# Low parts of the fixed weights on TensorE and ScalarE within round 0's search, state decay on ScalarE

## The chip, the cores and the metric

One NeuronCore of a Trainium2 chip runs the kernel. Its engines work side by side and meet through semaphores: TensorE (PE in the profile; PEld is its weight load), VectorE (DVE), ScalarE (ACT), GpSimd (POOL) and SyncE (SP), which issues most of the transfers. The time is device microseconds of one execution; a figure given for a kernel is the median of three runs.

## The reference

Three stages follow each other, all in fp32:

```python
# 1. gated linear attention: B=4, H=8, S=768, head size 48
for t in range(S):
    state = alpha[:, :, t, :, None] * state + k_t outer v_t
    y[:, :, t] = q_t @ state
x = y as 3072 tokens x 384
# 2. greedy mixture of experts: 8 experts, 384 tokens each
logits = x @ w_gate
#    all (token, expert) pairs in falling order of logit; a token goes to the first
#    expert with room left
out[mask] = relu(x[mask] @ w1[e]) @ w2[e]        # 384 -> 1024 -> 384
# 3. one more layer for all tokens, with squared relu
h = x @ w_in; r = max(h, 0); y = (r * r) @ w_out   # 384 -> 2048 -> 384
```

## The kernel before

**Precision.** A product that has to be near fp32 is made of three fast fp32r products: high part by high part, high by low, low by high. The high part of a matrix is its rounding to fp32r, the low part what the rounding leaves. So each weight matrix is needed twice in SBUF. The weights of stage 3, w_in and w_out, are the same for all tokens; they are called the fixed weights here and lie in SBUF as `wi_hi`, `wi_lo`, `wo_hi`, `wo_lo`. They come in twelve pieces of 128 x 1024 (`PC_FIX`), through three slots of the tile `raw`: a load by SP (`load_fixed`, L351), the high part by ScalarE (`high_fixed`, L515: a copy that rounds), the low part by GpSimd (`low_fixed`, L440: raw minus high). One piece is due at every second chunk of the attention (`FIX_AT`, L309); a slot is loaded again when both parts of its last piece are made.

**Attention.** The sequence is cut into chunks of 128 steps, six to a batch, four batches, so 24 chunks. All heads of a chunk are worked on together, in four pairs. For a chunk VectorE makes two scans over alpha (`rest`, L620, backwards: the decay from a step to the chunk's end; `fwd`, L628: its counterpart from the start), GpSimd scales k by `rest` and q by `fwd` (L430, L426), TensorE multiplies k with q (L930) to the scores, VectorE masks them into `probs` (L635), and TensorE adds two products into one bank: state by q (L942) and v by `probs` (L960). ScalarE copies the result to `x_col` (L525), from which TensorE makes rows (L911, stored to HBM) and the gate's logits (L917). Between chunks the state moves on: TensorE turns k around (L936), ScalarE copies it (`k_rows`, L542), TensorE makes k by v (L950), VectorE adds it to the state (`add_kv`, L646 in a batch's first chunk, L648 later) into `state_t`, and GpSimd multiplies `state_t` with the decay of the next chunk (`next_state`, L432), which gives the `state` that L942 of the next chunk reads. The last chunk of a batch has none of this.

Each engine works through its own instructions in the order in which they are written. VectorE's step c is: first scan of chunk c+1, reciprocal, second scan of c+1, two masks of c, state update of c. GpSimd's is: k and q of c+1, state decay of c, a low part. TensorE's is: scores, turning of k, state by q, rows of c-1, k by v, logits of c-1, `probs` by v. ScalarE's is: `x_col` of c-1, `k_rows` of c, row copy of c-1, a high part.

**Search.** A round of stage 2 finds the expert that fills up first and its tokens. It is a search for a threshold: eight steps, in each of which VectorE compares all tokens with a row of candidates (`compare`, L723, in two parts: 16 token tiles, then 8), TensorE counts what lies above for each expert (L976), VectorE asks which candidates meet the room (L767), TensorE forms how far the threshold moves (L999), and VectorE starts the next comparison. On TensorE this is `serve(r, h)` (L983) with h = 2t for the counts and 2t + 1 for L999, then h = 16, 17, 18 for what follows from the threshold: the expert's number and its tokens' places and numbers. The search of round r + 1 runs among the products of round r (lists `SERVE` and `DUTIES` say where), so only round 0's stands alone, between the attention and the first product.

**Rounds.** Each of eight rounds fetches its 384 tokens by number, multiplies with the expert's weights (two parts each, made in the round before or, for round 0, right after the search from `raw`) and then with the fixed weights. TensorE waits for all twelve low parts (`s_fix`, L1109) before round 0's products.

Of the kernel before, what the change touches and what calls it, by code (L numbers as in the profile page):

```python
# [5 lines left out]
def gla_greedy_moe_ffn_kernel(nc, qT, kT, aT, v, w_gate, w1, w2, w_in, w_out, out):  # L6
# [18 lines left out]
    P = 128  # L25
# [81 lines left out]
    with ctx:  # L107
# [12 lines left out]
        ident = sb("ident", [P, P], fp32)  # L120
        from_on = sb("from_on", [P, P], bf16)
# [51 lines left out]
        with ExitStack() as early:  # L173
# [15 lines left out]
            causal = sb("causal", [C, C], fp32, early)  # L189
        w1_hi = sb("w1_hi", [P, DB * F1], f32r)  # L190
# [16 lines left out]
        h_ps = bank[3:6]  # L207
        route_ps = bank[7]
# [40 lines left out]
        s_fix = sem("s_fix")  # L249

# [58 lines left out]
        FIX_AT = {2 + n * (NT - 5) // (PC_FIX - 1): n for n in range(PC_FIX)}  # L309

        def fixed_at(b, c):

            return FIX_AT.get(b * NC + c)

        assert len(FIX_AT) == PC_FIX and PC_FIX % SLOTS == 0 and PC_EXP % SLOTS == 0 and PC_EXP == 6

# [4 lines left out]
        def _(sp):  # L321
# [29 lines left out]
            def load_fixed(n):  # L351

                need(sp, s_whi, n - SLOTS + 1)
                need(sp, s_fix, n - SLOTS + 1)
                src, at = (w_in, n) if n < PC_IN else (w_out, n - PC_IN)
                flat = src.rearrange("p a n -> p (a n)")
                sp.dma_start(raw[:, n % SLOTS, :], flat[:, at * PIECE:(at + 1) * PIECE]).then_inc(s_raw[n % SLOTS], 16)

            def turn(b):
                for c in range(NC):  # L360
# [4 lines left out]
                    n = fixed_at(b, c - 1) if c else fixed_at(b - 1, NC - 1)  # L365
                    if n is not None and n + SLOTS < PC_FIX:
                        load_fixed(n + SLOTS)

            for n in range(SLOTS):
                load_fixed(n)  # L370
            for b in range(B):
                turn(b)


            def load_expert(r):
# [4 lines left out]
                for n in range(PC_EXP):  # L380
                    flat = (w1, w2)[n % 2][bass.ds(e, 1)].rearrange("o p a n -> (o p) (a n)")
                    need(sp, s_whi, PC_FIX + PC_EXP * r + n - SLOTS + 1)
                    if isinstance(r, int) and r == 0 and n < SLOTS:
                        need(sp, s_fix, PC_FIX - SLOTS + n + 1)
# [11 lines left out]
        def _(pool):  # L396
# [35 lines left out]
            def next_state(b, c):  # L432

                need(pool, s_t, b * KV + c + 1)
                need(pool, s_y, b * NC + c)
                gp.tensor_tensor(state[:, (c + 1) % 2], state_t[:],  # L436
                                 by_pair(rest[:, (c + 1) % 2])[:, :, 0:1].to_broadcast([R, NP, R]), ALU.mult
                                 ).then_inc(s_state, 1)

            def low_fixed(n):  # L440

                need(pool, s_whi, n + 1)
                hi, lo = piece_of(n)
# [709 lines left out]
```

## Time and profile before

| | |
|---|---|
| median of 3 runs | 894.15 us (893.33 to 894.48) |
| profiled execution | 896.27 us, span 894.5 us |
| mean granted TensorE clock | 0.959 of full speed |
| busy TensorE / VectorE / ScalarE / GpSimd | 813.1 / 567.2 / 286.5 / 345.0 us |
| loads and stores by SP's queue | 55.12 MB |

The span runs from the first to the last instruction of the profiled execution. The attention takes up the first 167 us of it, round 0's search and the fetch of its tokens the next 53 us, the eight rounds the rest. Busy time is the sum of an engine's instructions; an instruction that has started and is held up inside counts as busy all the while. A granted clock of 1.00 is 2.4 GHz, one of 0.50 is 1.2 GHz.

### The profile page before, as it was taken

How to read it: one execution, taken by the hardware profiler on the slowest of the kernel's cores; microseconds unless marked ns; L12 is line 12 of the kernel's file. 1: busy time of each engine (PE TensorE's matmuls, PEld its weight loads, DVE VectorE, ACT ScalarE, POOL GpSimd, SP SyncE). 2: the span in 40 equal slices, each digit the busy share in tenths (PEclk: the TensorE clock that was granted, in tenths of full speed). 3: DMA queues.
4: the chain of work that ended last, by engine and by line, in shares of the span. 5: the costliest groups of instructions: out<-in, count | busy, mean ns of one | idle time of the engine just before them, and what ended most of it. 6: DMA issues, size and time to landing. Idle time of an engine off the chain costs nothing.

```text
span 894.5 us, 18262 instructions
## 1 busy us (share of the span) xinstructions
PE 813.1 (91%) x6632; PEld 775.6 (87%) x6632; DVE 567.2 (63%) x1128; ACT 286.5 (32%) x525; POOL 345.0 (39%) x299
## 2 busy tenths in 40 slices
PE   5898989422999999999999999999999999999995
PEld 4787878422999999999999999999999999999995
DVE  7799899676657566755766585668566752533210
ACT  2232333103123513441253225222613352353332
POOL 9899899102014402530252035113401440341233
PEclk9999899755999999999999999999999999999998
DMA  6986661004002300320121013002300230230000
GB/s 185 263 257 185 187 188 58 27 7 162 1 2 80 111 4 0 110 83 0 68 78 47 0 70 97 26 0 70 97 26 0 87 107 1 71 98 27 1 1 26
DMA packets 28295, 65.09 MB, mean 73 GB/s; under 512 B 5216, under 2 KB 11360, under 8 KB 28256
## 3 DMA queue, kind: packets, MB, share of 16 engines
q1 hardware_dynamic: 25184, 55.12, 20.3%
q0 software_dynamic: 3072, 9.44, 3.3%
q8 instruction: 26, 0.43, 0.2%
q14 instruction: 13, 0.11, 0.0%
HBM read 55.10 MB, written 9.44 MB: 72 GB/s over the span
## 4 chain that ended last, share of the span: by engine, by line
PE 69%; DVE 10%; POOL 8%; issue 6%; SPq 3%; DMA 2%; ACT 1%; DVEq 0%; POOLq 0%; ACTq 0%
PE bank L1014 15%; PE bank L1016 14%; PE bank L1015 13%; PE bank L1091 7%; PE bank L1092 6%; PE bank L1093 6%; PE bank L976 4%; POOL state L436 2%; POOL k_sb L430 1%; POOL q_sb L426 1%; SPq L330 1%; POOL wo_lo L444 1%; PE bank L1024 1%; POOL h_lo L490 1%; PE bank L942 1%
## 5 line engine op out<-in xcount | busy, mean ns | idle before, releaser
L490 POOL TENSOR_TENSOR h_lo<-sq_h,h_hi 128x384 fp32r<-128x384 f32 x128 | 141.7, 1107 | 439.0 <-ACT h_hi L587 439.0
L857 DVE SCALAR_TENSOR_TENSOR sq_h<-bank,relu_h 128x384 f32<-128x384 f32 x128 | 71.3, 557 | 132.8 <-ACT relu_h L582 127.7
L1014 PE MATMUL bank<-x_hi,wi_hi 128*128 128x384 f32 x384 | 132.1, 344 | 0.4 <-DVE x_lo L851 0.4
L1091 PE MATMUL bank<-wo_hi,h_hi 128*128 128x384 f32 x384 | 131.6, 343 | 0.7
L1016 PE MATMUL bank<-x_hi,wi_lo 128*128 128x384 f32 x384 | 129.6, 337 | 0.0
L1092 PE MATMUL bank<-wo_lo,h_hi 128*128 128x384 f32 x384 | 129.5, 337 | 0.0
L1093 PE MATMUL bank<-wo_hi,h_lo 128*128 128x384 f32 x384 | 129.3, 337 | 0.0
L1015 PE MATMUL bank<-x_lo,wi_hi 128*128 128x384 f32 x384 | 128.7, 335 | 0.0
L587 ACT CAST h_hi<-sq_h 128x384 fp32r<-128x384 f32 x128 | 65.7, 513 | 148.7 <-DVE sq_h L857 148.7
L582 ACT ACTIVATE relu_h<-bank 128x384 f32<-128x384 f32 x128 | 62.8, 491 | 93.3 <-PE bank L1016 92.3
L574 ACT ACTIVATE h_hi<-bank 128x384 fp32r<-128x384 f32 x64 | 31.5, 492 | 158.2 <-PE bank L1016 158.2
L1091 PEld LDWEIGHTS bank<-wo_hi,h_hi 128*128 128x128 f32 x384 | 72.1, 188 | 2.0 <-POOL h_lo L490 1.5
L1014 PEld LDWEIGHTS bank<-x_hi,wi_hi 128*128 128x128 f32 x384 | 72.4, 188 | 1.0 <-issue 1.0
L1015 PEld LDWEIGHTS bank<-x_lo,wi_hi 128*128 128x128 f32 x384 | 72.2, 188 | 0.0
L1016 PEld LDWEIGHTS bank<-x_hi,wi_lo 128*128 128x128 f32 x384 | 72.2, 188 | 0.0
L1092 PEld LDWEIGHTS bank<-wo_lo,h_hi 128*128 128x128 f32 x384 | 72.1, 188 | 0.0
L1093 PEld LDWEIGHTS bank<-wo_hi,h_lo 128*128 128x128 f32 x384 | 72.0, 188 | 0.0
L1014 PE MATMUL bank<-x_hi,w_hi 128*128 128x384 f32 x192 | 68.7, 358 | 1.2 <-DVE x_lo L840 1.2
L846 DVE SCALAR_TENSOR_TENSOR h_lo<-bank,h_hi 128x384 fp32r<-128x384 f32 x64 | 35.2, 556 | 52.3 <-ACT h_hi L574 50.7
L1014 PE MATMUL bank<-h_hi,w_hi 128*128 128x384 f32 x192 | 66.2, 345 | 0.0
L1016 PE MATMUL bank<-x_hi,w_lo 128*128 128x384 f32 x192 | 65.4, 341 | 0.0
L1015 PE MATMUL bank<-x_lo,w_hi 128*128 128x384 f32 x192 | 65.3, 340 | 0.0
(158 smaller groups left out, 1600.6 us busy)
## 6 DMA issues: line engine op xcount, KB each, us to landing
raw<-in_w SPq DMA_DIRECT2D x48, 512.0 KB, 3.9
a_sb<-in_alpha SPq DMA_DIRECT2D x48, 96.8 KB, 2.7
k_sb<-in_k SPq DMA_DIRECT2D x48, 96.0 KB, 2.7
q_sb<-in_q SPq DMA_DIRECT2D x48, 96.0 KB, 2.8
v_sb<-in_v SPq DMA_DIRECT2D x24, 192.0 KB, 3.3
x_rows<-x_row SPq DMA_DIRECT2D x24, 192.0 KB, 2.7
raw<-in_w_in SPq DMA_DIRECT2D x6, 512.0 KB, 6.3
raw<-in_w_out SPq DMA_DIRECT2D x6, 512.0 KB, 4.5
```

What stands on the lines that cost most here:

```text
L490: gp.tensor_tensor(h_lo[:, (FB1 + m) % NB, :], sq_h[:, m % 2, :], h_hi[:, (FB1 + m) % NB, :].bitcast(fp32), ALU.subtract).then_inc(s_sqlo, 1)
L582: sc.activation(relu_h[:, m % 2, :], h_ps[(DB + FB1 + m) % NB][:, 0:CAP], ACT.Relu).then_inc(s_relu, 1)
L587: sc.copy(h_hi[:, (FB1 + m) % NB, :], sq_h[:, m % 2, :]).then_inc(s_sqhi, 1)
L846: V.scalar_tensor_tensor(h_lo[:, m % NB, :], h_ps[(DB + m) % NB][:, 0:CAP], 0.0, h_hi[:, m % NB, :].bitcast(fp32), ALU.max, ALU.subtract). ...
L857: V.scalar_tensor_tensor(sq_h[:, m % 2, :], h_ps[(DB + FB1 + m) % NB][:, 0:CAP], 0.0, relu_h[:, m % 2, :], ALU.max, ALU.mult).then_inc(s_f ...
L976: last = T.matmul(count_ps[:, 0:E], ge[:, c, :], best[:, c, :], start=(c == 0), stop=(c == NT - 1))
L1014: T.matmul(ps, w_hi, m_hi_, start=start, stop=False)
L1015: T.matmul(ps, w_hi, m_lo_, start=False, stop=False)
L1016: return T.matmul(ps, w_lo, m_hi_, start=False, stop=stop)
L1091: T.matmul(ps, h_hi[:, o, toks], wo_hi[:, cols], start=(m == 0), stop=False)
L1092: T.matmul(ps, h_hi[:, o, toks], wo_lo[:, cols], start=False, stop=False)
L1093: last = T.matmul(ps, h_lo[:, o, toks], wo_hi[:, cols], start=False, stop=(m == FB2 - 1))
```

## The change

GpSimd no longer forms low parts of the fixed weights, and no longer decays the state.

The state decay goes to ScalarE: four multiplications of 112 x 112 with a column of `rest` as scale, at the end of a chunk's turn on ScalarE, in front of the copy to `x_col` of the same chunk. VectorE's first scan, which writes `rest`, now also waits for the decay that last read that buffer, counted as `b * KV + max(c - 2, 0)`; for a batch's first chunk that is every decay of the batches before.

The fixed weights are loaded later. Pieces 0 to 2 go to `raw` ahead of the last batch; the nine others go, after the last chunk's rows are stored, to a tile `staged` of their own, which lies in SBUF over tiles that only the attention uses. High parts are made by ScalarE after the attention. A low part is made by TensorE in two halves, as identity times raw (fp32) plus negated identity times high part (fp32r), summed in a bank; ScalarE copies each half from the bank to its place. TensorE makes four of these 24 halves before the search, two after each odd `serve`, and the last four after `serve(0, 17)`. `over_w1_hi` is never read or written; it only takes up room.

```diff
             causal = sb("causal", [C, C], fp32, early)
+        with ExitStack() as between:
+            sb("over_w1_hi", [P, DB * F1], fp32, between)
+            staged = sb("staged", [P, 3 * SLOTS, PIECE], fp32, between)
         w1_hi = sb("w1_hi", [P, DB * F1], f32r)
...
         h_ps = bank[3:6]
+        low_ps = (bank[0], bank[1], bank[3], bank[4])
         route_ps = bank[7]
...
-        FIX_AT = {2 + n * (NT - 5) // (PC_FIX - 1): n for n in range(PC_FIX)}
-        def fixed_at(b, c):
-            return FIX_AT.get(b * NC + c)
-        assert len(FIX_AT) == PC_FIX and PC_FIX % SLOTS == 0 and PC_EXP % SLOTS == 0 and PC_EXP == 6
+        def stage(n):
+            if n < SLOTS:
+                return raw[:, n, :]
+            return staged[:, n - SLOTS, :]
+        assert PC_FIX == 4 * SLOTS and PC_FIX % SLOTS == 0 and PC_EXP % SLOTS == 0 and PC_EXP == 6
...
-                need(sp, s_whi, n - SLOTS + 1)
-                need(sp, s_fix, n - SLOTS + 1)
                 src, at = (w_in, n) if n < PC_IN else (w_out, n - PC_IN)
                 flat = src.rearrange("p a n -> p (a n)")
-                sp.dma_start(raw[:, n % SLOTS, :], flat[:, at * PIECE:(at + 1) * PIECE]).then_inc(s_raw[n % SLOTS], 16)
+                sp.dma_start(stage(n), flat[:, at * PIECE:(at + 1) * PIECE]).then_inc(s_stage[n], 16)
...
                     store_rows(b, c)
-                    n = fixed_at(b, c - 1) if c else fixed_at(b - 1, NC - 1)
-                    if n is not None and n + SLOTS < PC_FIX:
-                        load_fixed(n + SLOTS)
-            for n in range(SLOTS):
+            for b in range(B):
+                if b == B - 1:
+                    for n in range(SLOTS):
+                        load_fixed(n)
+                turn(b)
+            for n in range(SLOTS, PC_FIX):
                 load_fixed(n)
-            for b in range(B):
-                turn(b)
...
-            def next_state(b, c):
-                need(pool, s_t, b * KV + c + 1)
-                need(pool, s_y, b * NC + c)
-                gp.tensor_tensor(state[:, (c + 1) % 2], state_t[:],
-                                 by_pair(rest[:, (c + 1) % 2])[:, :, 0:1].to_broadcast([R, NP, R]), ALU.mult
-                                 ).then_inc(s_state, 1)
-            def low_fixed(n):
-                need(pool, s_whi, n + 1)
-                hi, lo = piece_of(n)
-                gp.tensor_tensor(lo, raw[:, n % SLOTS, :], hi.bitcast(fp32), ALU.subtract).then_inc(s_fix, 1)
             def attention(b, last):
...
                         scale_q(nb, n)
-                    if c < KV:
-                        next_state(b, c)
-                    if fixed_at(b, c) is not None:
-                        low_fixed(fixed_at(b, c))
...
-                need(act, s_raw[n % SLOTS], 16 * (n // SLOTS + 1))
-                sc.copy(piece_of(n)[0], raw[:, n % SLOTS, :]).then_inc(s_whi, 1)
+                need(act, s_stage[n], 16)
+                sc.copy(piece_of(n)[0], stage(n)).then_inc(s_whi, 1)
+            def low_fixed(n):
+                for half in range(2):
+                    job = 2 * n + half
+                    need(act, s_low, job + 1)
+                    cols = slice(half * PIECE // 2, (half + 1) * PIECE // 2)
+                    sc.copy(piece_of(n)[1][:, cols], low_ps[job % 4][:]).then_inc(s_fix, 1)
...
                         xt_ps[:].rearrange("t (p h r) -> t p h r", p=NP, h=HH)[:, :, :, 0:D]).then_inc(s_xr, 1)
+            def next_state(b, c):
+                need(act, s_t, b * KV + c + 1)
+                need(act, s_y, b * NC + c)
+                need(act, s_rest, b * NC + c + 2)
+                for p in range(NP):
+                    last = sc.mul(state[:, (c + 1) % 2, p], state_t[:, p], rest[:, (c + 1) % 2, p * G:p * G + 1])
+                last.then_inc(s_state, 1)
...
                         rows(b, c - 1)
-                    if fixed_at(b, c) is not None:
-                        high_fixed(fixed_at(b, c))
+                    if c < KV:
+                        next_state(b, c)
...
             rows(B - 1, NC - 1)
+            act.wait_ge(s_cst, CST0 + 8)
+            sc.mul(minus[:], ident[:], -1.0).then_inc(s_whi, 1)
+            for n in range(PC_FIX + 1):
+                if n < PC_FIX:
+                    high_fixed(n)
+                if n > 0:
+                    low_fixed(n - 1)
...
-                need(act, s_raw[n % SLOTS], (PC_FIX // SLOTS + n // SLOTS + 1) * 16 + r * (16 * PC_EXP // SLOTS))
+                need(act, s_raw[n % SLOTS], (n // SLOTS + 1) * 16 + r * (16 * PC_EXP // SLOTS))
                 sc.copy(exp_piece_of(n)[0], raw[:, n % SLOTS, :]).then_inc(s_whi, 1)
...
                 need(dve, s_k, b * NC + c)
+                need(dve, s_state, b * KV + max(c - 2, 0))
                 V.tensor_tensor_scan(rest[:, c % 2, ::-1], a_sb[:, c, ::-1], one_at_gap[:, ::-1], 0.0, ALU.mult, ALU.add
...
+            def low_fixed(first, end):
+                for job in range(first, end):
+                    n, half = job // 2, job % 2
+                    cols = slice(half * PIECE // 2, (half + 1) * PIECE // 2)
+                    need(pe, s_whi, n + 2)
+                    need(pe, s_fix, job - 3)
+                    T.matmul(low_ps[job % 4][:], ident[:], stage(n)[:, cols], start=True, stop=False)
+                    T.matmul(low_ps[job % 4][:], minus[:], piece_of(n)[0][:, cols], start=False, stop=True).then_inc(s_low, 1)
+            pe.wait_ge(s_prob, HH * NT)
+            pe.wait_ge(s_t, B * KV)
+            low_fixed(0, 4)
             for h in range(HANDS):
                 serve(0, h)
+                if h < 2 * STEPS and h % 2 == 1:
+                    low_fixed(h + 3, h + 5)
+                elif h == 2 * STEPS + 1:
+                    low_fixed(h + 3, h + 7)
+                    assert h + 7 == 2 * PC_FIX
+            pe.wait_ge(s_fix, 2 * PC_FIX)
             token_columns(0)
-            pe.wait_ge(s_fix, PC_FIX)
             with pe.Fori(0, E - 2) as r:
...
             ffn(E - 2, True)
```

## Rows read from the trace of the kernel before

**Rows 1.** Windows: stretch, us, busy PE, PEld, DVE, ACT, POOL; PEclk, DMA, GB/s.

```profile
100.00:120.00 20.00, 17.80 (x200) 16.10 (x199) 19.53 (x22) 7.10 (x12) 19.98 (x12) 1.00 0.63 188
...
173.00:185.00 12.00, 4.61 (x100) 3.59 (x100) 9.57 (x26) 0.00 (x0) 0.00 (x0) 0.50 0.00 1
```

**Rows 2.** Chain of waits, in the attention: start us, us, what.

```profile
110.57 2.31 POOL wo_lo L444
```

**Rows 3.** Timeline of VectorE, a step with a low part: start us, us, engine, line.

```profile
108.60 1.23 DVE L620 TENSOR_TENSOR_SCAN rest<-a_sb,one_at_gap 112x516 f32<-112x516 f32 x1
...
110.08 3.89 DVE L628 TENSOR_TENSOR_SCAN fwd<-a_sb,inv_at 112x516 f32<-112x516 f32 x1
...
114.00 1.29 DVE L635 TENSOR_TENSOR probs<-bank,causal 128x512 f32<-128x512 f32 x2
115.21 0.71 DVE L648 TENSOR_TENSOR state_t<-bank,state 48x192 f32<-48x192 f32 x2
```

**Rows 4.** Timelines of GpSimd and VectorE at a batch boundary.

```profile
89.40 1.18 POOL L430 TENSOR_TENSOR k_sb<-k_sb,rest 112x512 f32<-112x512 f32 x1 [1.17 <-DVE rest L620]
...
87.36 1.96 DVE L620 TENSOR_TENSOR_SCAN rest<-a_sb,one_at_gap 112x516 f32<-112x516 f32 x1
...
89.57 2.10 DVE L628 TENSOR_TENSOR_SCAN fwd<-a_sb,inv_at 112x516 f32<-112x516 f32 x1
91.59 1.26 DVE L635 TENSOR_TENSOR probs<-bank,causal 128x512 f32<-128x512 f32 x2
```

**Rows 5.** Timeline of TensorE, one step of batch 0.

```profile
22.51 1.08 PE L960 MATMUL bank<-probs,v_sb 128*48 128x128 f32 x16
23.52 1.16 PE L930 MATMUL bank<-q_sb,k_sb 48*128 48x128 f32 x16
...
25.06 1.04 PE L942 MATMUL bank<-q_sb,state 112*112 112x128 f32 x8
25.93 0.55 PE L911 MATMUL bank<-ident,x_col 112*128 112x112 f32 x4
...
29.09 1.16 PE L930 MATMUL bank<-q_sb,k_sb 48*128 48x128 f32 x16
```

**Rows 6.** Lines of ScalarE, attention: ns min/median/max, first and last start.

```profile
L551 ACT COPY k_sb<-k_sb x4: 613/614/618, 2.6 to 4.2; 32x512 f32<-32x512 f32 x4
...
L518 ACT CAST wi_hi<-raw x6: 1045/1048/1050, 28.9 to 79.6; 128x1024 fp32r<-128x1024 f32 x6
...
L525 ACT COPY x_col<-bank x24: 579/586/588, 17.4 to 164.8; 112x512 f32<-112x512 f32 x24
```

**Rows 7.** Timeline of VectorE: first and last state update.

```profile
16.37 0.72 DVE L646 COPY state_t<-bank 48x192 f32<-48x192 f32 x2 [1.13 <-PE bank L950]
...
159.07 0.71 DVE L648 TENSOR_TENSOR state_t<-bank,state 48x192 f32<-48x192 f32 x2
```

**Rows 8.** Timeline of TensorE in round 0's search.

```profile
173.06 0.96 PE L976 MATMUL bank<-best,hot 128*128 128x8 bf16 x24 [6.12 <-DVE hot L731]
...
174.34 0.19 PE L999 MATMUL bank<-meets,gap_of 128*128 128x8 bf16 x1 [0.32 <-DVE meets L767]
...
187.04 0.19 PE L999 MATMUL bank<-meets,gap_of 128*128 128x8 bf16 x1 [0.32 <-DVE meets L767]
...
194.27 0.19 PE L999 MATMUL bank<-meets,gap_of 128*128 128x8 bf16 x1 [0.39 <-DVE meets L767]
...
196.16 0.19 PE L1002 MATMUL bank<-new_here,ones 128*128 128x8 bf16 x1 [1.70 <-DVE new_here L756]
...
203.43 0.59 PE L979 MATMUL bank<-pay,hot 128*128 128x6 bf16 x16 [5.53 <-DVE hot L826]
```

**Rows 9.** Timeline of TensorE in round 0's products.

```profile
228.12 0.33 PE L1014 MATMUL bank<-x_hi,w_hi 128*128 128x384 f32 x1
...
228.29 0.33 PE L1015 MATMUL bank<-x_lo,w_hi 128*128 128x384 f32 x1
```

**Rows 10.** DMA issues of the page: count, KB each, us to landing.

```profile
raw<-in_w SPq DMA_DIRECT2D x48, 512.0 KB, 3.9
```

## What the change does to the time: a prediction

> **What bounds the kernel now.** I read the windows first, then the chain of waits, then the time-ordered rows of one attention step, then those of round 0's search. In the attention stage GpSimd never rests: 19.98 us busy of 20, with VectorE at 19.53 and TensorE at 17.80 [rows 1]. The chain of waits runs through GpSimd there, and a piece of low parts alone stands on it with 2.31 us [rows 2]. VectorE has almost no gap either, but part of that is waiting inside an instruction: the second scan of a step (L628) lasts 3.89 us while GpSimd runs the state decay and then a low-part subtraction [rows 3]. At a batch boundary, where GpSimd has neither of them to do, the same scan lasts 2.10 us and ends 1.09 us after the k scaling has ended (89.40 + 1.18 = 90.58; 89.57 + 2.10 = 91.67) [rows 4]. So a scan and a GpSimd product exclude each other; a scan by itself needs about 1.1 us. After the attention the search is a chain VectorE, TensorE, VectorE with TensorE idle most of the time and its clock at half (1.2 GHz) [rows 1]. The rounds behind it, from about 220 us on, are not touched, so the sum is made over these two stretches.
>
> **Attention: what goes and what is late next.** Between the first state update (16.37) and the last (159.07) lie 22 steps in 142.70 us, 6.49 on average [rows 7]; one with a low-part piece takes 7.3 (108.60 to 115.92) [rows 3]. Off GpSimd go 12 low-part subtractions and 20 state decays. Two bounds remain for a step.
>
> VectorE: first scan 1.23 [rows 3]; from its end (89.32) to the first mask (91.59) 2.27, with the k scaling let in first [rows 4]; mask to state update 1.21; update and gap 0.75 [rows 3]. Sum 5.5. I keep the 1.0 us of waiting behind the k scaling: GpSimd will now be idle when the first scan ends, and in the boundary rows it then started 0.08 us later, ahead of the second scan.
>
> TensorE: batch 0 has steps with no low part and no stall; the scores start at 23.52 and again at 29.09, so 5.57 a step [rows 5]. None of its instructions goes, so it stays.
>
> Both bounds nearly coincide, and I take 5.6 for them together. Bounds: 5.5 if they mesh perfectly, 6.0 if each now and then waits for the other; the row of TensorE is the nearest, it is this very loop.
>
> The last chunk of a batch lacks the update (minus 0.75 on VectorE) but carries the new wait: the scan of the next batch's first chunk wants all state decays of this batch, so the one just released by the update before it. Queued behind it on VectorE are the reciprocal, the second scan and the masks, and GpSimd and TensorE wait for those. It costs the decay itself, taken below as 1.2, and two signals, 1.3 in all, plus 0.1 where a q scaling meets the next scan: 5.5 - 0.75 + 1.3 + 0.1 = 6.2. Three batches have a successor: 19 x 5.6 + 3 x 6.2 = 125.0 against 142.7, **-17.7 us**.
>
> **The decay on ScalarE.** Four products of 112 x 112, SBUF to SBUF, with a column as scale, which no row shows. Copies from SBUF took 0.614 for 512 columns and 1.05 for 1024 [rows 6], so 0.85 ns a column and 0.18 fixed: 0.28 for 112, 1.1 for four. Ends: 0.8 if they overlap a little, 2.46 if each costs as much as the 512-column copy. I take 1.2, a little over the line through both rows. Is it covered? Let the masks end at 0. The update ends at 0.7, the decay runs from 0.77 to about 2.0, and the x columns copy queued behind it (0.59, [rows 6]) ends near 2.5. TensorE meanwhile does the second product of the chunk (1.01 to the next scores) and 1.54 until it wants both results (22.51, 23.52, 25.06) [rows 5]: 0.05 + 1.01 + 1.54 = 2.6. Covered by 0.1 only; any more than 1.3 us for the four is paid in each step. In the tail after the last update TensorE has fewer instructions ahead (no transposes of k), so the copy is 0.4 late there: **+0.4**.
>
> A rule speaks against this part: the Trainium skill, "VectorE: DVE Perf Modes", section "The TRN2 errata", says that operations of VectorE and ScalarE that read SBUF pay a fixed cost each, and advises tiles of at least 512 elements. Its formula for ScalarE gives 0.28 us for 112 columns as an estimate, like the line above, and the two rows agree with it (0.61 and 1.04). The Trainium skill, "ScalarE: Activation LUTs", section "What ACT_TABLE_LOAD costs", adds about 0.09 for a scale read from a column, which no row here shows: four would then take 1.2 to 1.5 by estimate, and at 1.5 the sum would lose 0.2 x 22 = 4.4 us.
>
> **Start and DMA.** The three 512 KB loads that stood in front of batch 1's input now come before the last batch, where no other load is due. Batch 0's x-row store will queue less; I book nothing extra, since 5.6 a step already assumes no stall there. Nine pieces are loaded only after the last store. One 512 KB load landed in a median 3.9 us [rows 10]; issued one behind the other at that pace even the ninth would land 35 us later, and overlapped much earlier. ScalarE asks for the fourth piece some 6 us in and for one more every 3.4 us, so they are hidden if they overlap even twofold.
>
> **Search: what is added.** 24 jobs of half a piece. A job is one fp32 product of 512 columns and one fp32r product. Eight fp32 matmul records (two per product) of 128 columns take 25.06 to 25.93, so 0.109 each [rows 5]; 512 columns cost 2 x 0.435 = 0.87. An fp32r product of 384 columns takes 0.17 start to start (228.12, 228.29) [rows 9], so 0.23 for 512. A job: 1.10 at full clock. Ends: 0.66 if fp32 ran at fp32r's rate, 2.2 at half clock.
>
> Jobs 0 to 3 start when ScalarE has made the negated identity and the first high piece, 1.0 after the attention, and end at 5.4; TensorE sat idle for 6.12 there [rows 8]. Hidden. Then two jobs follow each of the eight gap products (L999), in front of the next counts in TensorE's queue. A step becomes 0.15 + 2.20 + 24 counts + 0.32, where 0.32 is what now lies between the end of the counts (174.02) and L999 (174.34) [rows 8]. The counts took 0.96 at half clock [rows 8]; at full clock I take 0.75. So 3.42. Before, four steps took 12.70 (174.34 to 187.04) and three 7.23 (to 194.27) [rows 8]: 7 x 3.42 - 19.93 = **+4.0**. The jobs after the last one delay the product at 196.16 (1.89 later): 2.35 - 1.89 = **+0.5**. The four at the end (4.4) fit in the 5.53 that TensorE idles before L979 [rows 8]. ScalarE's share of a step is one cast of 1.05 and two copies of 0.59 [rows 6], 2.2 of 3.42, and there are four banks, so it keeps up. Its last copies end about when the first expert weights arrive; those wait for tokens anyway.
>
> **Sum.** -17.7 + 0.4 + 4.0 + 0.5 = -12.8 us. The profiled execution took 896.27 and would take 883.5; the median of the runs, 2.1 lower, becomes 894.15 - 12.8 = 881.3.
>
> **Rivals.**
> *ScalarE becomes the link (slower).* The x columns copy sits behind the decay. Beyond 1.3 us for the four products every step waits; at 1.9 (0.47 each) the gain is gone, since 22 x 0.58 = 12.8. At 0.614 each it is 22 x 1.16 = 25.5: 881.3 + 25.5 = 907. For it: cover of 0.1 only, and no row has the form. Against: the line through the SBUF copies. 6 in 100.
> *TensorE keeps half clock in the search (slower).* A step would be 0.15 + 4.4 + 0.96 + 0.32 = 5.83: 7 x 5.83 - 19.93 = 20.9, last product 2.7, first four jobs 3.7, last four 3.3, together 30.6 instead of 4.5: 907. For it: 0.50 all through the search now. Against: TensorE was busy 4.61 of 12 us there and at 1.00 where it was busy 17.80 of 20 [rows 1]; with the jobs it is over 90%. 4 in 100.
> *Meshing costs 0.4 a step.* VectorE and TensorE within 0.1 of each other, ScalarE in between with 0.1 cover: 22 x 0.4 = 8.8, so 890. 18 in 100.
> *More than I count.* VectorE gets its scan in before the k scaling, and jobs cost nearer 0.66: up to 2.0 less in the attention, 4 less in the search: 875. 10 in 100.
> *It is a swap.* Something in the attention that I don't see, input for instance, holds the step near 6.3: no change, 894. 3 in 100.
>
> **Numbers.** My own case has 59 in 100, between 877 and 886. The range of 873 to 890 takes in the meshing case and the better one and leaves out the swap and the two that end at 907. 0.2% (1.8 us) is about what a measurement tells from no change. Faster: 0.86, same 0.04, slower 0.10.
>
> **What would show it.** GpSimd half idle in the attention; the second scan near 2.1 us everywhere; state updates 5.6 apart and about 6 over a batch end; the four products within 1.3 us; L999 3.4 apart in all of the search with the clock at 1.00; the first count released by VectorE, not by a job. Steps above 6 us, or the product with the state waiting for x columns, would prove the attention part wrong; L999 over 4 us apart the search part.

## The result, and the profile after

The changed kernel takes 887.37 us (median of 9 runs, 883.88 to 893.38); the kernel before, run beside it, 893.98 (9 runs). The ratio is 0.9936 with a 95% interval of 0.9908 to 0.9964: faster by 6.6 us (the medians) where 12.8 were forecast. The direction is right and 887.37 lies inside the range of 873 to 890, but half of the gain is missing. The profiled execution took 885.33 us (span 883.1, mean granted clock 0.986).

The windows of the kernel after (stretch, us, busy PE, PEld, DVE, ACT, POOL, then PEclk, DMA share, GB/s): attention, a stretch behind the end of batch 0, and the search.

```profile
100.00:120.00 20.00, 18.20 (x212) 16.81 (x209) 18.25 (x22) 7.41 (x18) 8.62 (x8) 1.00 0.62 173
46.00:50.00 4.00, 4.00 (x36) 3.51 (x37) 3.54 (x4) 0.59 (x1) 1.78 (x2) 0.57 0.63 184
160.00:172.00 12.00, 10.83 (x117) 6.16 (x116) 8.62 (x24) 7.25 (x11) 0.00 (x0) 1.00 0.43 172
```

Against [rows 1], GpSimd falls from 19.98 to 8.62 us of 20, and in the search the clock stands at 1.00 instead of 0.50, with TensorE busy 10.83 of 12. Both were foretold. The second row was not: TensorE is busy in all of it, and the granted clock is 0.57 on average, so for most of it 1.2 GHz.

The timeline of VectorE, ScalarE and TensorE (start, us, line, [idle before <- releaser]): the end of batch 0, then a whole step with the decay on ScalarE, the copy to `x_col` behind it and the product that reads the state.

```profile
38.83 0.71 DVE L659 TENSOR_TENSOR state_t<-bank,state 48x192 f32<-48x192 f32 x2
40.93 1.23 DVE L631 TENSOR_TENSOR_SCAN rest<-a_sb,one_at_gap 112x516 f32<-112x516 f32 x1 [1.39 <-ACT state L534]
...
97.51 0.71 DVE L659 TENSOR_TENSOR state_t<-bank,state 48x192 f32<-48x192 f32 x2
...
98.26 1.22 ACT L534 ACTIVATE state<-state_t,rest 112x112 f32<-112x112 f32 x4 [1.05 <-DVE state_t L659]
...
99.41 0.59 ACT L519 COPY x_col<-bank 112x512 f32<-112x512 f32 x1
...
99.74 2.10 DVE L639 TENSOR_TENSOR_SCAN fwd<-a_sb,inv_at 112x516 f32<-112x516 f32 x1
...
100.83 1.04 PE L953 MATMUL bank<-q_sb,state 112*112 112x128 f32 x8
...
103.07 0.71 DVE L659 TENSOR_TENSOR state_t<-bank,state 48x192 f32<-48x192 f32 x2
```

The step is 103.07 - 97.51 = 5.56 long where [rows 3] had 7.3, and the second scan is down from 3.89 to 2.10. At the batch's end the first scan waits 1.39 us for the decay on ScalarE.

The timeline of TensorE: behind the end of batch 0, the same place behind batch 1, and round 0's search.

```profile
45.89 1.86 PE L971 MATMUL bank<-probs,v_sb 128*48 128x128 f32 x16 [2.17 <-DVE probs L646]
47.68 1.99 PE L941 MATMUL bank<-q_sb,k_sb 48*128 48x128 f32 x16
...
81.60 1.08 PE L971 MATMUL bank<-probs,v_sb 128*48 128x128 f32 x16 [1.80 <-DVE probs L646]
82.61 1.16 PE L941 MATMUL bank<-q_sb,k_sb 48*128 48x128 f32 x16
...
157.35 0.95 PE L987 MATMUL bank<-best,hot 128*128 128x8 bf16 x24 [0.59 <-DVE hot L742]
158.63 0.18 PE L1010 MATMUL bank<-meets,gap_of 128*128 128x8 bf16 x1 [0.32 <-DVE meets L778]
158.72 1.10 PE L1124 MATMUL bank<-raw,ident 128*128 128x512 f32 x2
159.26 0.79 PE L1125 MATMUL bank<-wi_hi,minus 128*128 128x512 f32 x1
...
162.13 0.18 PE L1010 MATMUL bank<-meets,gap_of 128*128 128x8 bf16 x1 [0.39 <-DVE meets L778]
...
183.08 0.18 PE L1010 MATMUL bank<-meets,gap_of 128*128 128x8 bf16 x1 [0.39 <-DVE meets L778]
...
185.44 0.18 PE L1013 MATMUL bank<-new_here,ones 128*128 128x8 bf16 x1
```

The first two groups are the new wait seen from TensorE. It stands still for 2.17 and 1.80 us until VectorE's masks come. Behind batch 0 the same products then take 1.86 and 1.99 us, at 1.2 GHz; behind batch 1 they take 1.08 and 1.16, at 2.4 GHz. From the last state update of a batch to the first of the next it is 13.44 us in the one case (38.83 to 52.27) and 11.83 in the other: such a fall of the clock costs 1.6. The search is nearly as worked out: a gap product (the product with `gap_of`, L1010 here) every 3.50 where 3.42 were forecast (24.45 for seven steps where [rows 8] had 19.93), the first count released by VectorE, the last product 2.36 behind.

### The profile page after: what moved, and what is told of

It is laid out like the page before. It is cut to its first block, busy times and chain, and to the rows that moved or that the text cites. A ratio compares the mean times of both kernels' runs of the same rounds, so it can differ in the third digit from the quotient of the medians.

```text
span 883.1 us, 18492 instructions
## 1 busy us (share of the span) xinstructions
PE 831.9 (94%) x6704; PEld 783.1 (89%) x6704; DVE 553.1 (63%) x1128; ACT 323.7 (37%) x630; POOL 262.1 (30%) x267
## 4 chain that ended last, share of the span: by engine, by line
PE 75%; DVE 12%; issue 7%; POOL 3%; ACT 1%; DMA 1%; DVEq 0%; POOLq 0%; ACTq 0%
PE bank L1025 15%; PE bank L1027 14%; PE bank L1026 14%; PE bank L1102 7%; PE bank L1103 6%; PE bank L1104 6%; PE bank L987 4%; DVE probs L646 2%; DVE rest L631 2%; PE bank L1124 2%; PE bank L941 1%; PE bank L971 1%; PE bank L1035 1%; PE bank L953 1%; POOL h_lo L476 1%
```

## The experiments

The experiments answer three questions: what the new wait costs, which half of the change earned the gain, and what the jobs cost in the search. One table for all, the first two columns from the one profiled execution of each kernel: attention from the first state update to the last; the three batch ends, from the last update of a batch to the first of the next; the median of the runs.

| kernel | attention | batch ends | median us | ratio, 95% |
|---|---|---|---|---|
| before, as shown | 142.70 | 11.37, 15.33, 11.35 | 893.98 | |
| before_again | 140.34 | 12.80, 13.88, 11.37 | 893.81 | 1.000 (0.998 to 1.002) |
| after | 126.48 | 13.44, 11.83, 11.84 | 887.37 | 0.9936 (0.9908 to 0.9964) |
| again | 127.75 | 13.44, 13.39, 11.84 | 887.58 | 0.9927 (0.9903 to 0.9950) |
| exact_wait | 120.48 | 10.47, 10.47, 10.48 | 881.40 | 0.9858 (0.9843 to 0.9874) |
| filled_gap | 124.58 | 11.84, 11.83, 11.85 | 885.48 | 0.9908 (0.9894 to 0.9923) |
| low_parts_only | 119.34 | 10.47, 10.47, 10.47 | 878.67 | 0.9838 (0.9826 to 0.9851) |
| decay_only | 145.86 | 13.80, 13.63, 13.79 | 901.83 | 1.0093 (1.0075 to 1.0110) |
| jobs_in_gaps | 118.78 | 10.46, 10.48, 10.48 | 877.25 | 0.9811 (0.9793 to 0.9829) |
| kept_clock | 119.49 | 10.47, 10.47, 10.46 | 877.71 | 0.9816 (0.9796 to 0.9836) |
| jobs_early | 119.22 | 10.48, 10.46, 10.48 | 874.84 | 0.9779 (0.9759 to 0.9798) |

**again**: the changed kernel once more, nothing edited.

> The changed kernel once more, for a second profile and five more times. Theory A (the clock of TensorE falls at batch ends of the attention, in some executions at one of the three, in others at more): time and clock go together, 882 to 893 us with a granted clock of 0.988 to 0.975, and in the profile every batch end with a fall takes about 36.0 us to the next, every one without 34.1. Theory B (the executions differ in the search or in the rounds): batch lengths as in the first profile, L1010 spacing or rounds differ.

Measured 887.58, the profiled execution 887.23. Its windows around the three batch ends, in the columns above:

```profile
36.00:56.00 20.00, 17.65 (x184) 16.19 (x185) 16.51 (x20) 6.63 (x17) 8.01 (x7) 0.91 0.66 181
74.00:94.00 20.00, 18.20 (x193) 16.75 (x192) 16.67 (x22) 7.05 (x17) 8.07 (x7) 0.91 0.58 161
110.00:126.00 16.00, 14.19 (x169) 12.92 (x168) 14.14 (x19) 5.85 (x16) 6.53 (x6) 1.00 0.67 182
```

TensorE behind batch 1:

```profile
82.00 1.95 PE L971 MATMUL bank<-probs,v_sb 128*48 128x128 f32 x16 [1.79 <-DVE probs L646]
```

Two falls here, one in the first profile: the batch end behind batch 1 took 13.39 here and 11.83 there, and this execution is 1.9 us longer. TensorE's wait there was the same 1.8 us in both. So the fall is not decided by the kernel alone. The times of the changed kernel scatter over 9.5 us; three falls would make 4.8 of that, and what the two slowest executions (892.98 and 893.38) held besides isn't shown.

**exact_wait**: the scan of a batch's first chunk waits for one decay fewer. It overwrites the other of the two `rest` buffers than the last decay reads, so it doesn't need that one.

```diff
-                need(dve, s_state, b * KV + max(c - 2, 0))
+                need(dve, s_state, b * KV + max(c - 2, 0) - int(c == 0))
```

> The first scan of a batch waits for the decay that last read its buffer (one count less), not for the newest one. Theory A: the 1.39 us stall goes at three batch ends (4.2 us) and with it most of TensorE's 2.2 us gap, so the clock stays at 1.00 and the times lie within 3 us: 879 to 882, 5 to 9 below the changed kernel. Theory B: 4 below the changed kernel and still spread over 8 to 9 us.

Measured 881.40, six below the change. VectorE over the end of batch 0:

```profile
39.24 0.71 DVE L659 TENSOR_TENSOR state_t<-bank,state 48x192 f32<-48x192 f32 x2
39.98 1.23 DVE L631 TENSOR_TENSOR_SCAN rest<-a_sb,one_at_gap 112x516 f32<-112x516 f32 x1
...
49.71 0.72 DVE L657 COPY state_t<-bank 48x192 f32<-48x192 f32 x2 [0.16 <-PE bank L961]
```

The scan follows the update at once; every batch end is 1.37 shorter than the undisturbed 11.84, and the granted clock stays at 1.00 in all of the attention. 126.48 - 120.48 = 6.0 us of attention are gone: 3 x 1.37 and one fall of 1.6 make 5.7, and the first step is 0.3 shorter. Behind the attention the clock falls once in this execution (147.3 to 150.7); from the last state update to the first gap product that costs 0.7.

**filled_gap**: the wait is kept; TensorE gets seven products in it that nobody reads.

```diff
+                    if c == NC - 1 and b < B - 1:
+                        for n in range(7):
+                            T.matmul(count_ps[:, 0:P], ident[:], ident[:], start=True, stop=True)
```

> The wait stays; TensorE gets seven products of the identity with itself (about 1.5 us, results unused) in the gap at the three batch ends. Theory A: clock 1.00 at all three, batches of 34.1 to 34.3 us, times within 3 us, median 2 to 5 below the changed kernel. Theory B: median and spread as in the changed kernel or up to 1 us slower.

Measured 885.48, and four runs within 0.6 us of each other. TensorE at the end of batch 0, and two gap products in round 0 with a window between them:

```profile
43.70 1.75 PE L970 MATMUL bank<-ident 128*128 128x128 f32 x14
46.04 1.08 PE L974 MATMUL bank<-probs,v_sb 128*48 128x128 f32 x16 [0.59 <-DVE probs L646]
...
213.56 0.19 PE L1013 MATMUL bank<-meets,gap_of 128*128 128x8 bf16 x1 [0.40 <-DVE meets L778]
...
220.95 0.18 PE L1013 MATMUL bank<-meets,gap_of 128*128 128x8 bf16 x1
```

```profile
214.00:217.00 3.00, 3.00 (x11) 3.00 (x11) 2.81 (x6) 0.49 (x1) 0.00 (x0) 0.50 0.00 0
```

The gap is about as long as in the changed kernel (43.70 to 46.04), but only 0.59 of it is idle; the product behind it runs at 2.4 GHz (1.08), all three batch ends take 11.84, and the scatter of the times is gone. With exact_wait this splits the wait: 1.37 us for each of three stops, and 1.6 for each fall of the clock that follows one. The Trainium skill, "TensorE: Matmul & The Clock Gate", section "HAM oscillation — how this bites in real kernels", tells of a kernel whose products start throttled because TensorE waited for a transfer ahead of them, and advises ordering the work so that it stays warm. The trace shows the same of a wait for VectorE: 1.86 us behind the idle gap, 1.08 behind the filled one, for the same sixteen records.

The time fell by less than the attention. This profiled execution has no fall in the attention and still took 885.70, against 885.33 in the first profile of the changed kernel, which has one. The loss is at round 0's start: the half clock that follows TensorE's wait for the tokens lasts to 217.6 here, 4.0 us past round 0's first gap product, and the second comes 7.39 behind the first (5.55 in the changed kernel, where that half clock ends before the first). Other profiles go the same way: 1.2 us past it and 6.04 in exact_wait, 3.2 us and 7.01 in before_again. TensorE has no gap there, so in that stretch its clock sets the time. What decides how long the half clock lasts isn't shown.

**low_parts_only**: the low parts as in the change, the decay back on GpSimd, and so no wait of the scan.

```diff
+            def next_state(b, c):
+
+                need(pool, s_t, b * KV + c + 1)
+                need(pool, s_y, b * NC + c)
+                gp.tensor_tensor(state[:, (c + 1) % 2], state_t[:],
...
+                    if c < KV:
+                        next_state(b, c)
...
-                need(dve, s_state, b * KV + max(c - 2, 0))
```

> Low parts as in the change, the state decay back on GpSimd (no wait of the scan for it). If the decay had to leave GpSimd as the prediction had it: steps between 5.6 and 6.0 us and 883 to 890. If not (theory C: with the low parts gone a step is bound by TensorE at 5.57 wherever the decay runs, and the decay on ScalarE only brought the wait at batch ends): steps 5.57, batches about 33, 878 to 883, below the changed kernel.

Measured 878.67, nearly nine below the change and 15.0 below the kernel before, run beside it (893.67). Its window in the attention:

```profile
100.00:120.00 20.00, 20.00 (x230) 18.55 (x229) 19.10 (x25) 5.27 (x10) 16.56 (x12) 1.00 0.74 229
```

GpSimd, 16.56 of 20 with the decays, has room for them; TensorE, 20.00 of 20, now sets the step (5.56). The move to ScalarE relieved an engine that was no longer the bound, and paid for it with a wait. Most of that price was the wait's count: exact_wait keeps the decay on ScalarE and lies 2.7 above this kernel, not 8.7. In the attention 1.1 of these 2.7 show, in the first step of batches 1 to 3 (5.57 there, 5.15 here).

**decay_only**: the other half alone. The low parts stay on GpSimd, spread over the attention as in the kernel before; the decay is on ScalarE, with the change's wait.

The edit against the kernel before:

```diff
-            def next_state(b, c):
...
-                    if c < KV:
-                        next_state(b, c)
                     if fixed_at(b, c) is not None:
                         low_fixed(fixed_at(b, c))
...
+                for p in range(NP):
+                    last = sc.mul(state[:, (c + 1) % 2, p], state_t[:, p], rest[:, (c + 1) % 2, p * G:p * G + 1])
+                last.then_inc(s_state, 1)
...
                     if fixed_at(b, c) is not None:
                         high_fixed(fixed_at(b, c))
+                    if c < KV:
+                        next_state(b, c)
...
+                need(dve, s_state, b * KV + max(c - 2, 0))
```

> The state decay on ScalarE as in the change, with its wait at batch ends; low parts as before (GpSimd, every second chunk, no jobs in the search). By theory C (the low parts on GpSimd are what costs, the decay next to nothing): a chunk with a low part still takes about 7 us, since the 2.35 us subtraction now meets the next first scan, the others 5.57; attention 1 to 5 us shorter than before, batch ends 1.3 longer; 889 to 893. If the decay's leaving GpSimd is worth a good part of the gain: 880 to 886.

Measured 901.83, slower than the kernel before by 0.75% to 1.1%: neither theory had that. The timeline of a step with a low part, several engines, and before it two rows of batch 0:

```profile
36.89 0.48 ACT L521 COPY x_row<-bank 128x384 f32<-128x384 f32 x1 [4.93 <-DMA x_rows<-x_row]
...
39.96 1.13 PE L944 MATMUL bank<-q_sb,state 112*112 112x128 f32 x8 [2.50 <-ACT x_col L515]
...
68.74 2.36 POOL L436 TENSOR_TENSOR wi_lo<-raw,wi_hi 128x1024 fp32r<-128x1024 f32 x1
69.50 2.68 DVE L622 TENSOR_TENSOR_SCAN rest<-a_sb,one_at_gap 112x516 f32<-112x516 f32 x1
...
75.77 0.71 DVE L650 TENSOR_TENSOR state_t<-bank,state 48x192 f32<-48x192 f32 x2
```

The low part now meets the first scan instead of the second, which lasts 2.68 for 1.23; the step takes 7.01 (68.76 to 75.77) where [rows 3] had 7.3, but a step without a low part takes 5.57 where the kernel before has 5.15 to 5.28, so nothing is saved. All three batch ends take 13.6 to 13.8, two of them with a fall of the clock. And in batch 0 a cast of 1.05 us and the decay follow on ScalarE on a copy that was 4.93 us late, and TensorE waits 2.50 for the x columns behind them. In all the attention is 145.86, 5.5 more than before_again, and the two profiled executions (899.23 and 894.22) lie 5.0 apart. The profiled execution is the fastest of its six; what the others lose beyond it isn't shown.

**jobs_in_gaps**: low_parts_only with the 24 jobs spread otherwise: four ahead of the search, one in each of its eight steps, four behind `serve(0, 17)`, eight while the tokens are fetched. ScalarE's copies follow in that order, so the high parts of the first expert weights come later too.

```diff
                 if h < 2 * STEPS and h % 2 == 1:
-                    low_fixed(h + 3, h + 5)
+                    low_fixed(4 + h // 2, 5 + h // 2)
                 elif h == 2 * STEPS + 1:
-                    low_fixed(h + 3, h + 7)
-                    assert h + 7 == 2 * PC_FIX
+                    low_fixed(12, 16)
+                elif h == HANDS - 1:
+                    low_fixed(16, 2 * PC_FIX)
```

> low_parts_only with the 24 jobs where TensorE idles: four before the search, one (not two) in each of the eight steps, four after serve 17, eight after serve 18 while the tokens are fetched. If the search was lengthened by TensorE's queue alone (two jobs of 1.1 in gaps of 1.1 to 1.8): steps back at 3.1 and 2.3 to 2.4 us, the search 4 to 5 us shorter than in low_parts_only. Theory A adds: TensorE comes to round 0's first products without the 12 us pause, so they run at 1.00 from the start, 1 to 3 us less. Together 871 to 875. If ScalarE or the expert weights behind its copies set the start of round 0 instead: 876 to 879.

Measured 877.25 where 871 to 875 were expected: most of the gain did not come. TensorE's timeline and a window of the search:

```profile
158.45 0.19 PE L1014 MATMUL bank<-meets,gap_of 128*128 128x8 bf16 x1 [0.39 <-DVE meets L780]
158.55 2.04 PE L1128 MATMUL bank<-staged,ident 128*128 128x512 f32 x2
159.60 1.42 PE L1129 MATMUL bank<-wi_hi,minus 128*128 128x512 f32 x1
160.82 0.84 PE L991 MATMUL bank<-best,hot 128*128 128x8 bf16 x24
162.05 0.19 PE L1014 MATMUL bank<-meets,gap_of 128*128 128x8 bf16 x1 [0.39 <-DVE meets L780]
```

```profile
156.00:177.00 21.00, 18.73 (x169) 9.93 (x168) 12.16 (x39) 9.18 (x12) 0.00 (x0) 0.50 0.11 45
```

With one job a step the clock went down at the second step and stayed at 0.50, the job's records last nearly twice as long (2.04 and 1.42 where 1.10 and 0.79), and the step takes 3.60: one job at 1.2 GHz costs what two cost at 2.4. The seven steps took 24.74 against 24.45. The forecast's rival of the half clock, given up for a search with two jobs a step, is real with one. What was gained came behind the search: round 0's first product starts 2.4 us earlier than in low_parts_only (199.78 against 202.20), because the tokens land 7.1 us after their first fetch is issued where it took 10.4 there. In both the fetch runs beside loads of expert weights, which here come later; whether that is the reason was not tried. From round 0's first to its second gap product 1.4 go again, the clock being at 0.50 there.

**kept_clock**: low_parts_only with 42 products that nobody reads while TensorE waits for the tokens, and four more ahead of round 0's first products.

```diff
             pe.wait_ge(s_fix, 2 * PC_FIX)
+            for n in range(42):
+                T.matmul(low_ps[0][:, 0:P], ident[:], ident[:], start=True, stop=True)
             token_columns(0)
+            for n in range(4):
+                T.matmul(low_ps[0][:, 0:P], ident[:], ident[:], start=True, stop=True)
```

> The kernel of low_parts_only with products added that nothing reads: 42 products of the identity with itself (128 columns, about 0.25 us each) after the search, while TensorE waits 12.0 us for the tokens, and 4 more between the tokens' transpositions and the first products of round 0. Theory: in low_parts_only the clock stands at 1.2 GHz from the search's end until 205.9 because of those 12.0 us, so the nine transpositions take 2.16 instead of about 1.2 and the first products 0.52 instead of 0.33 each; with the clock kept the transpositions give 1.0 and the first stretch of products up to 1.6: 876.0 to 877.0 against 878.67. Rival: those first products wait for counts of the next search anyway (the gaps behind them), and the fall comes a little later instead, as it did in jobs_in_gaps: 877.7 to 878.7. A second rival: the added products end after the tokens have come and push them back: over 879.

Measured 877.71 (877.36 to 878.7): no gain beyond the scatter. TensorE in this kernel:

```profile
198.86 2.18 PE L1033 MATMUL bank<-ident,xg 128*128 128x128 f32 x9 [2.55 <-DMA xg<-x_rows,ids_next]
...
202.29 0.43 PE L1023 MATMUL bank<-x_hi,w_hi 128*128 128x384 f32 x1
...
207.75 0.18 PE L1008 MATMUL bank<-meets,gap_of 128*128 128x8 bf16 x1 [1.63 <-DVE meets L776]
```

The first products now run at 2.4 GHz (0.43 and 0.33 against 0.69 and 0.52), but the gap product behind them stands at 207.75, in low_parts_only at 207.66: it waits 1.63 us for VectorE's search of round 1. For this stretch the rival holds: up to the first gap product VectorE is the link, and TensorE's half clock costs nothing there. Behind it that is no longer so, as filled_gap shows. And the theory's other part was not put to the test: the added products end 2.55 us before the tokens come, the clock falls all the same, and the nine transpositions take 2.18, as without them (2.16).

**jobs_early**: jobs_in_gaps with two jobs in each of the first four steps, none in the last four, five behind `serve(0, 17)` and seven while the tokens are fetched, and kept_clock's products (12 ahead of the tokens). The main lines of the edit, against jobs_in_gaps:

```diff
-                    low_fixed(4 + h // 2, 5 + h // 2)
+                    if h < 8:
+                        low_fixed(h + 3, h + 5)
                 elif h == 2 * STEPS + 1:
-                    low_fixed(12, 16)
+                    low_fixed(12, 17)
                 elif h == HANDS - 1:
-                    low_fixed(16, 2 * PC_FIX)
+                    low_fixed(17, 2 * PC_FIX)
...
+            for n in range(12):
+                T.matmul(low_ps[0][:, 0:P], ident[:], ident[:], start=True, stop=True)
             token_columns(0)
```

> The kernel of jobs_in_gaps with the jobs in other places, and the added products of kept_clock (12 instead of 42 ahead of the transpositions, and the same 4 behind): 4 jobs ahead of the search, 2 in each of its first four steps, none in the last four, 5 behind its last count, 7 while the tokens are fetched. jobs_in_gaps showed that one job a step costs 3.61 us at 1.2 GHz, as much as two at 2.4 GHz (3.50). Theory: a step has a job's time free only at the full clock, so the first four steps take 3.50 and the last ones 2.85 to 2.95, as in the kernel before, where the clock is low and no job lies in them: the search is 2.0 to 2.6 us shorter than in jobs_in_gaps, and the start of round 0 gains up to 1.5: 873 to 875 against 877.25. Rival: the seven jobs that start at the low clock (1.4 to 2.0 us each instead of 1.09) end after the tokens and give it back: 876.5 to 878.

Measured 874.84 (874.26 to 875.03), the best of all: 2.2% below the kernel before. TensorE in the search and at round 0's start:

```profile
162.54 0.18 PE L1013 MATMUL bank<-meets,gap_of 128*128 128x8 bf16 x1 [0.39 <-DVE meets L779]
...
165.98 0.18 PE L1013 MATMUL bank<-meets,gap_of 128*128 128x8 bf16 x1 [0.32 <-DVE meets L779]
...
168.34 0.18 PE L1013 MATMUL bank<-meets,gap_of 128*128 128x8 bf16 x1 [0.39 <-DVE meets L779]
...
173.16 0.19 PE L1013 MATMUL bank<-meets,gap_of 128*128 128x8 bf16 x1 [0.39 <-DVE meets L779]
...
199.54 0.43 PE L1028 MATMUL bank<-x_hi,w_hi 128*128 128x384 f32 x1 [0.62 <-DVE x_lo L854]
```

The steps without jobs take 2.36 to 2.41, not the 2.85 to 2.95 expected: that was a mean over two kinds of step. In the kernel before four steps take 12.70 / 4 = 3.18 and three 7.23 / 3 = 2.41 [rows 8]. Two jobs stretch both to 3.50, so a wide step pays 0.32 for them and a narrow one 1.09. In the wide steps they are nearly free. The search is 21.14 long, 3.6 less than in jobs_in_gaps, and the time fell by 2.4 (the two profiled executions lie 1.7 apart). Round 0's first product comes only 0.24 earlier (199.54 against 199.78): the jobs behind the search start at 1.2 GHz, and the tokens, though asked for 1.9 earlier, land at 196.32 against 196.16. The other 1.4 come behind that product, where the clock now stays at 2.4 GHz: the second gap product follows the first by 5.53, not 6.90.

**before_again**: the kernel before, for a second profile.

> The kernel before, unchanged, for a second profile of it. The forecast was summed against an execution of 896.27 us, 2.3 us above the median, whose attention took 142.70 us from the first state update to the last. Theory: that execution had one or two falls of the clock more than a usual one, so the attention takes 139.5 to 141.5 us here with the run within 1 us of the median (893 to 895). Rival: the attention is the same 142.7 in every execution and the 2.3 us lie behind it: 142.3 to 143.0.

Measured 893.81; the profiled execution took 894.22. VectorE in it, the first state update, the last of batch 0 and the last of all:

```profile
15.86 0.72 DVE L646 COPY state_t<-bank 48x192 f32<-48x192 f32 x2 [0.40 <-PE bank L950]
...
40.58 0.73 DVE L648 TENSOR_TENSOR state_t<-bank,state 48x192 f32<-48x192 f32 x2 [0.79 <-PE bank L950]
...
156.20 0.71 DVE L648 TENSOR_TENSOR state_t<-bank,state 48x192 f32<-48x192 f32 x2
```

140.34 us where [rows 7] give 142.70; the three batch ends add up to 38.05 in both. The 2.4 lie in batch 0: the last update comes 24.72 after the first, in the execution of the forecast 27.11. There, in the kernel before as it was profiled for the forecast, one row of ScalarE and one of TensorE show a late store and the clock behind it; the third row is ScalarE's in before_again:

```profile
37.65 0.48 ACT L531 COPY x_row<-bank 128x384 f32<-128x384 f32 x1 [6.30 <-DMA x_rows<-x_row]
...
39.62 2.05 PE L942 MATMUL bank<-q_sb,state 112*112 112x128 f32 x8 [2.29 <-ACT x_col L525]
...
36.29 0.48 ACT L531 COPY x_row<-bank 128x384 f32<-128x384 f32 x1 [4.93 <-DMA x_rows<-x_row]
```

The same product takes 1.13 at 38.25 in before_again. The theory's number holds, its cause about half: the last update of batch 0 comes at 43.48 against 40.58, 2.9 later. Of these, 1.4 are a store of rows that landed later (37.65 against 36.29), and 1.5 the fall of the clock that followed; 0.5 were there at the first update.

## Why the prediction missed half of the gain

- **The step in the attention: right.** 5.57 against 5.6, the second scan 2.10 everywhere, TensorE and VectorE meshing without loss. That rules out the rival of the meshing.
- **The decay on ScalarE: right, as far as it went.** The four products take 1.22 us together (1.2 taken), the x columns copy ends at 100.0 and the product with the state starts at 100.83: covered, by 0.8 where 0.1 was forecast. ScalarE did not become the link. With the charge for a scale column that the Trainium skill states, "ScalarE: Activation LUTs", section "What ACT_TABLE_LOAD costs", the prediction's estimate was 1.2 to 1.5; the trace stands at the lower end.
- **The search: right within 0.7.** +4.5 and +0.5 for +4.0 and +0.5. The first count comes 0.6 late for the 0.4 taken. The clock stood at 1.00, so the rival of the half clock did not come about, and jobs_in_gaps shows it with one job a step.
- **The batch end: its length right, its consequence missed.** The forecast priced the new wait as 1.3 on VectorE, so 5.6 + 6.2 = 11.8 for a batch end; undisturbed ones take 11.84. This is the step that failed: the text names TensorE among those who wait and then charges nothing for TensorE's 1.8 to 2.2 idle us. In some executions its clock falls to 1.2 GHz there, at 1.6 us each. One fall gives 126.48, two give 127.75, where 125.0 was forecast. filled_gap shows it: with the wait kept and the falls gone, the attention takes 124.58. In again, which lies near the median, the two falls are 3.2 of the missing gain, its largest term.
- **The base: one execution taken for the usual one.** "The profiled execution took 896.27 and would take 883.5; the median of the runs, 2.1 lower, becomes 894.15 - 12.8 = 881.3" carries a difference over as if both kernels' executions lay equally far from their medians. The execution of before held a disturbance of 2.4 us in batch 0 (the late store and the fall behind it) that before_again doesn't have, so that much of the -17.7 was no gain; the first profile of after, 885.33, was a good one by 2.0.

From before_again to again, two executions near their medians, it adds up. The first update comes 1.1 later, the attention is 12.6 shorter, the first count 0.6 later behind it, the search 4.5 and the last product 0.5 longer. That makes -5.9 at the last product. Round 0's second gap product comes another 1.5 earlier, since in before_again the half clock reaches 3.2 us past the first one and in again it doesn't. The time around the span grows by 0.5 (1.7 to 2.2), for which no run gives a reason. Together -6.9, against -7.0 measured. The forecast of -12.8 misses this by 5.8: the falls are 3.2 of it and the base 2.4. The rest nearly cancels, and that is luck: the later first update, the search and the time around the span cost 2.3 more than was forecast, while round 0's start, which the forecast had as not touched, and the steps gave 1.9. Against its own execution the forecast missed by 1.8 (883.5 to 885.33), of which one fall is 1.6.

What the forecast never asked is what each half was worth. It took 12 subtractions and 20 decays off GpSimd as one sum; the subtractions alone give 15.0 us, and with them gone the decay's move costs 8.7, of which 6.0 go with a wait that counts one decay fewer (exact_wait). Why the first state update comes up to 1.1 us later in some executions (16.96 in again, 16.98 in jobs_in_gaps, 15.86 in before_again), and why one and the same wait of TensorE lowers the clock in one execution and not in the next, stays open; neither was tried.

## What to carry to other kernels

Price each half of a change against the bound that is left once the other half is in: an engine that has just lost its heaviest work needs no more relief, and the wait that comes with the second move is then a loss. Let a wait count only what its buffer needs: one decay too many was 6.0 us here. A wait costs twice where TensorE stands behind it, once as time and once, in some executions, as clock. Before extra work is put into the steps of a loop, split the loop's mean: the wide steps here took two jobs for 0.32 us, the narrow ones for 1.09. Profile the kernel before twice before a difference is carried over from one execution: 2.4 us here were in one of two.

## What the runs showed of the hardware

- The same wait of TensorE behind batch 1 (1.80 and 1.79 us) was followed by 2.4 GHz in the first profile of the changed kernel and by 1.2 GHz in the second: the length of the gap alone does not decide. In the two profiles the waits of 2.17 us behind batch 0 were both followed by a fall, the four of 1.79 to 1.81 by one.
- Thinning TensorE's work out can cost as much as it saves: with one job a step instead of two the clock stayed at 0.50 and the step went from 3.50 to 3.60.
- What a half clock costs depends on who is the link: ahead of round 0's first gap product nothing (207.75 in kept_clock, 207.66 without its products), behind it 1.8 us for 4.0 us of it (filled_gap).
- In the changed kernel VectorE's second scan lets GpSimd's k scaling in first at every step and takes 2.10, and the scan that meets a low part pays, whichever scan it is (3.89 for the second in the kernel before, 2.68 for the first in decay_only). With the decay on GpSimd as well (low_parts_only) the second scan takes 1.57 within a batch. The Trainium skill, "SBUF — State Buffer", section "SBUF: two separate sides", calls the pair of ports that the two engines share an exclusive lock, which the first to start holds for its whole instruction; the 2.10 and the 2.68 agree, since both scans end about 1.1 us after GpSimd's instruction.
